# A three-stage kernel on one core: the second network's split weights are stored in its first group and read back in its last two, and waits at phase changes are made finer

**Profiler page.** How to read it: one execution, slowest core, us unless ns; L and a number is a source line. 1 busy time by engine, 2 the same in 40 slices (tenths; PEclk the granted TensorE clock), 3 DMA queues, 4 the chain that set the end, 5 groups by cost and what they waited for, 6 DMA issues and landing times. The chain is left out here.

```text
span 2016.0 us, 32386 instructions
## 1 busy us (share of the span) xinstructions
PE 1970.4 (98%) x10993; PEld 1859.5 (92%) x10993; DVE 1644.8 (82%) x2434; ACT 850.2 (42%) x1674; POOL 1533.8 (76%) x1688
## 2 busy tenths in 40 slices
PE   8999999999999999999999899999999999899999
PEld 7888898899998999999999888999999999888898
DVE  5777988878777788888878888788888888888876
ACT  5773354433443322222222566322222223467775
POOL 5658989888775788787788777588887778788662
PEclk8999999999999999999999999999999999999999
DMA  8638878888888777777778312677777788422221
GB/s 154 121 99 286 299 287 296 313 304 309 302 306 284 250 264 248 262 249 261 258 250 281 105 64 76 223 255 259 267 248 254 248 274 274 140 63 63 95 74 53
DMA packets 257870, 439.47 MB, mean 218 GB/s; under 512 B 61898, under 2 KB 127852, under 8 KB 253612
## 3 DMA queue, kind: packets, MB, share of 16 engines
q1 hardware_dynamic: 214716, 318.94, 49.4%
q10 hardware_dynamic: 42128, 116.11, 15.5%
q0 software_dynamic: 864, 2.36, 0.5%
HBM read 315.11 MB, written 122.24 MB: 217 GB/s over the span
## 5 line engine op out<-in xcount | busy, mean ns | idle before, releaser
L1083 PE MATMUL psum<-x_hi_a,w_op 128*128 128x384 f32 x1296 | 440.4, 340 | 18.4 <-DVE c L1808 11.3
L835 POOL TENSOR_TENSOR h_op<-elu_all,h_op 128x384 fp32r<-128x384 f32 x359 | 365.6, 1037 | 114.4 <-ACT h_op L1414 113.6
L1086 PE MATMUL psum<-x_hi_a,w_op 128*128 128x384 f32 x1296 | 436.5, 337 | 0.0
L1085 PE MATMUL psum<-x_lo_a,w_op 128*128 128x384 f32 x1296 | 435.7, 336 | 0.0
L1414 ACT ACTIVATE h_op<-elu_all 128x384 fp32r<-128x384 f32 x359 | 184.2, 523 | 554.1 <-POOL elu_all L830 210.7
L1715 DVE TENSOR_TENSOR xT<-psum,xT 128x768 f32<-128x768 f32 x248 | 235.0, 951 | 68.5 <-PE psum L1177 64.6
L1083 PEld LDWEIGHTS psum<-x_hi_a,w_op 128*128 128x128 f32 x1296 | 244.1, 188 | 31.2 <-DVE c L1808 15.5
L792 POOL TENSOR_TENSOR w_op<-w_raw,w_op 128x256 fp32r<-128x256 f32 x224 | 204.5, 943 | 82.2 <-ACT w_op L1372 82.1
L1157 PE MATMUL psum<-w_op,h_op 128*128 128x512 f32 x672 | 264.3, 393 | 2.0 <-DVE acc L1838 1.1
L1159 PE MATMUL psum<-w_op,h_op 128*128 128x512 f32 x672 | 263.8, 393 | 0.0
L1158 PE MATMUL psum<-w_op,h_op 128*128 128x512 f32 x672 | 263.2, 392 | 0.0
(11 more groups left out here) (169 smaller groups left out, 4301.8 us busy)
## 6 DMA issues: line engine op xcount, KB each, us to landing
w_op<-kept_w SPq DMA_DIRECT2D x256, 512.0 KB, 4.9
w_op<-kept_w SPq DMA_DIRECT2D x128, 768.0 KB, 5.7
kept_w<-w_op ACTq DMA_DIRECT2D x31, 1792.0 KB, 6.4
w_raw<-in_moe_w_dram SPq DMA_DIRECT2D x64, 512.0 KB, 4.1
kept_w<-w_op ACTq DMA_DIRECT2D x32, 768.0 KB, 6.0
kept_w<-xT ACTq DMA_DIRECT2D x48, 512.0 KB, 4.2
w_raw<-in_moe_w_in_dram SPq DMA_DIRECT2D x24, 512.0 KB, 3.4
w_raw<-in_moe_w_out_dram SPq DMA_DIRECT2D x24, 512.0 KB, 3.8
```

Source lines behind the costliest of these rows:

```text
L835: pool.tensor_tensor(lo, seven_raw(q), hi.bitcast(f32), ALU.subtract).then_inc(sevens_lo, 1)
L1083: pe.matmul(d, wh[:, w, c, :], xh[:, c, :], start=(first and c == 0), stop=False, skip_group_check=more)
L1085: pe.matmul(d, wh[:, w, c, :], xl[:, c, :], start=False, stop=False, skip_group_check=more)
L1086: mm = pe.matmul(d, wl[:, w, c, :], xh[:, c, :], start=False, stop=(c == 1), skip_group_check=more)
```

**Starting point.**

| | before |
|---|---|
| median of 3 runs | 2014.09 us (2013.49 to 2015.18) |
| the profiled execution, its own time | 2017.8 us |
| its span | 2016.0 us |
| mean granted TensorE clock | 0.991 |
| TensorE busy | 1970.4 us (98%) |
| VectorE busy | 1644.8 us (82%) |
| GpSimd busy | 1533.8 us (76%) |
| ScalarE busy | 850.2 us (42%) |
| HBM read, written | 315.11 MB, 122.24 MB |

**Computes.**

```python
x = masked_attention(q, k, v)                 # 4 batches, 8 heads, 576 tokens, head size 64 -> x is 2304 x 512
# first network ("moe"): 8 experts, w1[e] 512 x 1024, w2[e] 1024 x 512
P = sinkhorn(exp(x @ w_gate))                 # 8 rounds over 2304 x 8
y = sum(P[:, e:e+1] * (maximum(x @ w1[e], 0) @ w2[e]) for e in range(8))
# second network ("moe2"): w_in 512 x 2048, w_out 2048 x 512
h = y @ w_in
g = where(h > 0, h, exp(minimum(h, 0)) - 1)   # ELU
out = g @ w_out                               # 2304 x 512, float32
```

**Modification.**

1. The scratch tensors `kept_w1` and `kept_w2` grow by 8 units. In phase second/0, SyncE's queue stores each unit's split weights (`keep_w1`, 1792 KB, and `keep_w2`, 1024 KB).
2. In phases second/1 and second/2 (`rereads`) these are read back with `load_again_w1` and `load_again_w2`. The raw loads, the weight sums and all the splits on ScalarE, VectorE and GpSimd are left out there.
3. For the units that still own a split after a fast phase, the four sums of `make_s` are made one a unit, further ahead.
4. In the last step of a fast phase ScalarE splits x (`split_x`) before `seven_hi(u, T_T4)` and `split_w2`, not behind them; VectorE does `split_w1_a(n + 1)` before `evict_seven(u, T_T1)`, where the unit owns one.
5. Where a fast phase begins, `seven` and `seven_hi` wait for the evictions and down products that their slot needs, not for all six.
6. The first exponential of the gates and one store (`keep_s2`) change their places in ScalarE's program.

```diff
+    def rereads(n):
+        return 0 <= n < U and PHASE[n] >= 4
+
+    def keeps(n):
+        return n < U_M or PHASE[n] == 2
+
+    def kept_at(n):
+        return n - FIRST[PHASE[n]] + (U_M if PHASES[PHASE[n]][0] else 0)
...
-        def make_s_at(n):
-            return n - 8 if after_fast(n) else n - 4 if after_fast(n - 1) else n - 2
         def split_w1_at(n):
-            return n - 6 if after_fast(n) else n - 2
+            return n - 11 if after_fast(n) else n - 2
         def load_w1_at(n):
-            return n - 10 if after_fast(n) else n - 6 if after_fast(n - 1) else n - 2
+            return n - 17 if after_fast(n) else n - 11 if after_fast(n - 1) else n - 2
         def own_w1(n):
-            return 1 < n < U and not is_fast(n)
+            return 1 < n < U and not is_fast(n) and not rereads(n)
+        def own_w2(n):
+            return n < U and not is_fast(n) and not rereads(n)
+        def sums_at(u):
+            for m in range(u + 2, u + 16):
+                if own_w1(m) and after_fast(m) and 0 <= u - (m - 15) < 4:
+                    return m, u - (m - 15)
+                if own_w1(m) and after_fast(m - 1) and 0 <= u - (m - 7) < 4:
+                    return m, u - (m - 7)
+            return None, None
+        def sums_lo_at(u):
+            for m in range(u + 2, u + 11):
+                if own_w1(m) and after_fast(m) and 0 <= u - (m - 10) < 4:
+                    return m, (1, 2, 0, 3)[u - (m - 10):u - (m - 10) + 1]
+                if own_w1(m) and after_fast(m - 1) and u == m - 2:
+                    return m, (1, 2, 0, 3)
+            return None, ()
...
+            def keep_w1(n):
+                sp.wait_ge(w1_lo_a, SIXES[n] + 1)
+                sp.wait_ge(w1_lo_s, 4 * SIXES[n] + 4)
+                sp.dma_start(kept_w1[kept_at(n), :, :, :],
+                             w1_op[w1_set(n)].rearrange("p v j c f -> p v (j c f)").bitcast(f32))\
+                    .then_inc(w1_kept[kept_at(n) % 2], 16)
+            def load_again_w1(n):
+                k = kept_at(n)
+                if after_fast(n):
+                    sp.wait_ge(up_done, 7 * FIRST[PHASE[n] - 1])
+                    sp.wait_ge(w1_kept[1], 16 * (kept_before(n) // 2))
+                else:
+                    sp.wait_ge(up_done, 7 * (n - 1))
+                sp.wait_ge(w1_kept[k % 2], 16 * (k // 2 + 1))
+                sp.dma_start(w1_op[w1_set(n)].rearrange("p v j c f -> p v (j c f)").bitcast(f32),
+                             kept_w1[k, :, :, :]).then_inc(w1_again[n % 2], 16)
... 
 # SyncE's steps
+                if U_M <= u and own_w2(u):
+                    keep_w2(u)
+                if U_M <= n and own_w1(n):
+                    keep_w1(n)
+                if rereads(u + 2) and u + 2 > FIRST[4]:
+                    load_again_w1(u + 2)
+                if rereads(n):
+                    load_again_w2(n)
...
 # TensorE, p1 and down
+                elif rereads(n):
+                    pe.wait_ge(w1_again[n % 2], 16 * ((n - FIRST[4]) // 2 + 1))
...
+                    if rereads(n):
+                        pe.wait_ge(w2_again[n % 2], 16 * ((n - FIRST[4]) // 2 + 1))
+                    else:
+                        pe.wait_ge(w2_lo_s, 4 * a + 4)
...
 # TensorE, seven
                 if first_fast(n) and q < 2:
-                    pe.wait_ge(evicted, GT * SIXES[n])
+                    pe.wait_ge(evicted, GT * SIXES[n] - 2 * (1 - q))
...
 # ScalarE, seven_hi
                 if first_fast(n) and q < HSLOTS:
-                    act.wait_ge(down_done, GT * SIXES[n])
-                    act.wait_ge(evicted, GT * SIXES[n])
+                    s = (7 * b + q) % HSLOTS
+                    if s == 4 and b == 0:
+                        act.wait_ge(evicted, GT * SIXES[n])
+                    elif s < 4:
+                        act.wait_ge(down_done, GT * SIXES[n] - (1 - s % 2) * HT)
...
 # ScalarE, fast_step
-                seven_hi(u, T_T4)
-                if not is_fast(n):
-                    split_w2(n)
                 for x in x_splits(n):
                     split_x(*x)
+                seven_hi(u, T_T4)
+                if own_w2(n):
+                    split_w2(n)
...
 # VectorE, fast_step
+                if not is_fast(n) and own_w1(n + 1):
+                    split_w1_a(n + 1)
                 evict_seven(u, T_T1)
...
                     evict_seven(u, T_H12)
-                    split_w1_a(n + 1)
                     elu_lo(n, H11, elu[E11][:, :])
```

More of the change, by code:

```diff
@@ L139, in build @@
             (col <= row) & (col // PER_RES == row // PER_RES)]
-    kept_w1 = nc.dram_tensor("kept_w1", (U_M, P, 2, 7 * 2 * P), f32).ap()
-    kept_w2 = nc.dram_tensor("kept_w2", (U_M, P, 2, 7 * W2_BLK), f32).ap()
+    kept_w1 = nc.dram_tensor("kept_w1", (U_M + U_F, P, 2, 7 * 2 * P), f32).ap()
+    kept_w2 = nc.dram_tensor("kept_w2", (U_M + U_F, P, 2, 7 * W2_BLK), f32).ap()
     kept_gate = nc.dram_tensor("kept_gate", (TT * (E + 1), P), f32).ap()
@@ L380, in build @@
         w2_kept = [sem(f"w2_kept_{s}") for s in range(2)]
+        w1_again = [sem(f"w1_again_{s}") for s in range(2)]
+        w2_again = [sem(f"w2_again_{s}") for s in range(2)]
         s2_made = sem("s2_made")
@@ L516, in build, with kept_before @@
         GATE_B = TT * (E + 1) - GATE_A
-        def make_s_at(n):
-            return n - 8 if after_fast(n) else n - 4 if after_fast(n - 1) else n - 2
         def split_w1_at(n):
-            return n - 6 if after_fast(n) else n - 2
+            return n - 11 if after_fast(n) else n - 2
         def load_w1_at(n):
-            return n - 10 if after_fast(n) else n - 6 if after_fast(n - 1) else n - 2
+            return n - 17 if after_fast(n) else n - 11 if after_fast(n - 1) else n - 2
         def own_w1(n):
-            return 1 < n < U and not is_fast(n)
+            return 1 < n < U and not is_fast(n) and not rereads(n)
[15 more added lines that the diff above has]
+            return None, ()
+        def kept_before(n):
+            return U_M if PHASE[n] < 3 else U_M + U_F
         def combine_at(u):
@@ L576, in keep_gates, with keep_w2, load_again_w2 @@
                 sp.dma_start(kept_gate[GATE_A:GATE_A + GATE_B, :], logits_t[0:GATE_B, 1, :]).then_inc(gate_kept, 16)
+            def keep_w1(n):
[4 more added lines that the diff above has]
+                    .then_inc(w1_kept[kept_at(n) % 2], 16)
+            def keep_w2(n):
+                sp.wait_ge(w2_lo_s, 4 * SIXES[n] + 4)
+                sp.dma_start(kept_w2[kept_at(n), :, :, 0:4 * W2_BLK],
+                             w2_op[:, n % 2, :, :, :].rearrange("p v i d -> p v (i d)").bitcast(f32))\
+                    .then_inc(w2_kept[kept_at(n) % 2], 16)
+            def load_again_w1(n):
[8 more added lines that the diff above has]
+                             kept_w1[k, :, :, :]).then_inc(w1_again[n % 2], 16)
+            def load_again_w2(n):
+                k = kept_at(n)
+                if after_fast(n):
+                    sp.wait_ge(seven_done, 7 * (SEVENS[n] - 1) + W2_FREE[0])
+                elif after_fast(n - 1):
+                    sp.wait_ge(seven_done, 7 * SEVENS[n])
+                else:
+                    sp.wait_ge(down_done, GT * (SIXES[n] - 1))
+                sp.wait_ge(w2_kept[k % 2], 16 * (k // 2 + 1))
+                sp.dma_start(w2_op[:, n % 2, :, :, :].rearrange("p v i d -> p v (i d)").bitcast(f32),
+                             kept_w2[k, :, :, 0:4 * W2_BLK]).then_inc(w2_again[n % 2], 16)
             def load_gates(n):
@@ L594, in load_back_w1 @@
                     sp.wait_ge(up_done, 7 * (n - 1))
-                    sp.wait_ge(w1_kept[w1_set(n)], 16 * (U_M // 2))
+                    sp.wait_ge(w1_kept[0], 16 * (kept_before(n) // 2))
                 else:
@@ L605, in load_back_w2 @@
                     sp.wait_ge(down_done, GT * (SIXES[n] - (1 if j == 0 else 0)))
-                    sp.wait_ge(w2_kept[0 if j == 0 else 1], 16 * (U_M // 2))
+                    sp.wait_ge(w2_kept[0 if j == 0 else 1], 16 * (kept_before(n) // 2))
                 else:
@@ L682, in _ @@
                     keep_gates()
-                if U_M <= n < U and not is_fast(n) and not after_fast(n):
+                if U_M <= n and own_w2(n) and not after_fast(n):
                     load_w2(n)
+                if U_M <= u and own_w2(u):
[6 more added lines that the diff above has]
+                    load_again_w2(n)
                 if first_fast(n + 1):
@@ L697, in _ @@
                     load_back_w2(n, 2)
-                for m in range(u + 3, u + 11):
+                for m in range(u + 3, u + 18):
                     if own_w1(m) and is_fast(m - 2) and load_w1_at(m) == u:
                         load_w1(m)
+                if u + 5 == FIRST[4]:
+                    load_again_w1(u + 5)
                 if own_w1(u + 4) and after_fast(u + 4):
@@ L860, in fast_step @@
                 seven_lo(u, T_T4)
-                if not is_fast(n):
+                if own_w2(n):
                     split_w2_lo(n)
```

(41 more changed lines are left out.)

**Outcome.** Faster: a run takes 1.2% less time than it did.

| | before | after |
|---|---|---|
| median (runs) | 2014.05 us (4) | 1988.88 us (4), 1987.36 to 1991.58 |
| ratio to before | | 0.9877, 95% interval 0.9862 to 0.9893 |
| the profiled execution, its own time | 2017.8 us | 1991.58 us |
| its span | 2016.0 us | 1989.8 us |

The account below looks back on a forecast made before the run. TensorE, busy for 98% of the span, was taken to set the time, so only its stalls and the clock lost behind them could be won. The terms 7 + 4 + 2 + 1 - 1 gave 13 us, so 2001 us, range 1994 to 2009.

Parts of the forecast that it names:

- The finer waits are worth at most 1 us: Where the fast phases begin: waiting only for needed evictions and down products wins at most 1 us, as TensorE hardly waits.
- The read-back, "7 us": From the beginning of second/1: taking the weight splits off VectorE and GpSimd shortens TensorE's waits for c12, winning 7 us.
- 4 and 2 us: TensorE's u3 stall: splitting x ahead of ScalarE's wait for GpSimd wins 4 us at second/1, 2 us at second/0.
- Loss from 2.8 MB more a unit, 1 us: Stores in second/0 and later read-backs of about 2.8 MB per unit cost 1 us; DMA engines are 20% to 24% busy.
- The forecast way to the other side: SyncE's in-order queue holds loads behind a store's wait; each of 24 units stalls TensorE half a us, giving 2020 us.

**Why the prediction was wrong.**

The forecast was 2001 us (1994 to 2009), 13 us won; measured were 1988.9 us and 25.2 us won. The direction and most mechanisms were right, the size was half. The main causes of the outcome, each by the time lost with that part alone put back: the read-back of split weights in second/1 and second/2, 10.3 us; the earlier exponential of the gates, 5.0 us; ScalarE's split of x ahead of its wait for GpSimd, 5.0 us; the finer waits where a fast phase begins, 3.9 us. Together 24.2 of 25.2 us. Each difference is uncertain by some 4 us, since two ratios to the kernel before go into it and the interval of each is about 0.16%, or 3 us, to either side; by these ratios the four are 10.5, 5.2, 5.2 and 5.6 us. So for the two smallest parts the medians alone settle little, and that the sum fits so well is partly luck. The traces, paired by the starts of TensorE's groups of products, say 9.3, 5.6, 3.9 and 3.2 us, or 22.0 of the 24.0 us that the change won there behind the attention. Stretches of unchanged code differed between paired traces by up to 1.5 us.

- **The step that failed: the exponential had no term in the sum.** The diff moved the first exponential of the gates ahead of ScalarE's weight splits, and the prediction put nothing for it in its sum, without a reason. In the trace before, VectorE waited 5.8 us for it, TensorE stalled 2.1 and 1.1 us, and the clock was 0.74 over 10 us. With this move alone made in the kernel before, the time fell by 4.9 us; with it put back in the changed kernel the time rose by 5.0 us. Of the 12 us by which the forecast missed, 5.0 are this term, 3.3 the read-back, 2.9 the finer waits and 1 a loss that did not come; the split of x took 1 us off, and the last us is not assigned. One look at VectorE's longest waits in the unit where the line stands would have priced it.
- **"The finer waits are worth at most 1 us, TensorE hardly waits there."** Mis-sized. Where the second fast phase begins TensorE stalled 0.4, 1.1 and 0.5 us before the change and not at all after it. With the coarse waits put back the three stalls were there again, the kernel took 3.9 us more, and 2.7 us of it stand at this place in the paired traces. ScalarE's first high part of that phase had been held 9.2 us, last by an eviction that its slot doesn't need; it is held 3.2 us with the finer waits. At the first fast phase TensorE stalls 1.1 us in all with the change as before it, and no gain is shown.
- **The read-back, "7 us".** The reason was right: VectorE is the limit in second/1, its splits go away, and TensorE's wait for c12, the last sum that VectorE makes in a unit, falls from 6.4 to 2.0 us. The stretches before gave 6.5 us for the first 40 us and 3 us for the rest, so 9.5 us, and the sum then took 7 without a reason. With the read-back left out the kernel took 10.3 us more. In this the prediction had left out a part: without the read-back the stall for u3 where second/1 begins, 1.4 us with the whole change, is 2.8 us.
- **TensorE's stall for the sum u3 where a phase of the second network begins, "4 and 2 us" for making the high part of x earlier.** Right in reason. The stall fell from 3.6 to 1.4 us at second/1 and to 2.8 us at second/0. With the split of x put back behind ScalarE's wait it was 2.3 and 3.5 us, and 5.0 us were lost (2.3 and 1.6 us in the paired traces), against 6 forecast. At second/0 VectorE's weight split now stands ahead of u3. It was put at 1.2 us; VectorE has two instructions of 1.26 and 1.23 us for it there, which took 0.68 and 0.42 us at their old place:

```profile
1120.78 1.26 DVE L1759 TENSOR_TENSOR w_op<-w_raw,w_op 128x512 fp32r<-128x512 f32 x1
1121.96 1.23 DVE L1762 TENSOR_TENSOR w_op<-w_raw,w_op 128x256 fp32r<-128x256 f32 x1
```
- **"Loss from 2.8 MB more a unit, 1 us."** None is seen. In second/1 and second/2 TensorE is left with the stall of 1.4 us for u3, one of 2.0 us for c12 and 0.6 us at the end, none put down to a DMA. Second/0, with the stores, is 2.3 us shorter than before. The forecast way to the other side, a queue of transfers that holds each unit up, did not occur.

The range was too narrow for a sum that left a changed line unpriced. Not isolated were the spread sums, the new place of one store and VectorE's order in the last fast step. One gain is not among the four parts. Just ahead of second/0 and of second/1 TensorE waited 1.1 us for an eviction by VectorE; 0.3 us are left, and 0.7 us are won at each place. The four kernels that have one part put back (the read-back, the split of x, the exponential, the coarse waits) win the same, so none of these parts does it alone; which of the lines not isolated does stays open. Beyond it, a gain and a loss in one stretch could hide each other. Of the 26.2 us between the two traces, 2.2 us arise in the attention part, whose code is unchanged.

**What to carry to other kernels.**

Give every moved line a term, even a zero, and take it from the waits of the engine that reads what the line writes: one small instruction behind others in a program order cost 5.0 us here, as much as any part but the read-back. When TensorE is busy for 98% of the span, sum its short stalls where a phase begins and add the clock lost behind them. Results that serve several phases can be cheaper read back than made anew, even at 2.8 MB instead of 1 MB a unit, where the DMA engines have room and the vector engines have not: their busy share in the first 40 us of second/1 rose from 0.24 to 0.39, and TensorE waited for none of the transfers there.

**What the runs showed of the hardware.**

**VectorE is slowed by GpSimd, for some instructions only.** VectorE and GpSimd in the changed kernel at the beginning of second/1 (start, duration, shapes):

```profile
1743.90 2.02 POOL L926 TENSOR_TENSOR xT<-acc,xT 128x768 f32<-128x768 f32 x1
1746.00 2.03 POOL L926 TENSOR_TENSOR xT<-xT,acc 128x768 f32<-128x768 f32 x1
```
```profile
1744.16 0.55 DVE L1893 TENSOR_TENSOR c<-psum,c 128x384 f32<-128x384 f32 x1
1744.63 1.71 DVE L1862 SCALAR_TENSOR_TENSOR h_op<-c,h_op 128x384 fp32r<-128x384 f32 x1
1746.26 0.54 DVE L1871 TENSOR_TENSOR c<-psum,c 128x384 f32<-128x384 f32 x1
1746.73 1.71 DVE L1857 SCALAR_TENSOR_TENSOR c<-c,elu_all 128x384 f32<-128x384 f32 x1
```

The two instructions that read both inputs from SBUF take 1.71 us and end 0.4 us behind GpSimd's. The two that read one input from PSUM take 0.55 us beside the same GpSimd work. The Trainium skill (SBUF — State Buffer, "SBUF: two separate sides") says that a VectorE instruction with two SBUF inputs and a GpSimd instruction that reads SBUF lock each other out for a whole instruction. The trace agrees: 1.71 us, of which some 1.3 us are wait. It can be a second, unforecast part of the read-back's gain. The low part of H11 in 1760 to 1960 us, before, after, and with the read-back left out (shortest/median/longest ns):

```profile
L1777 DVE SCALAR_TENSOR_TENSOR h_op<-elu_all,h_op x12: 662/988/2195, 1773.0 to 1953.0; 128x384 fp32r<-128x384 f32 x12
```
```profile
L1862 DVE SCALAR_TENSOR_TENSOR h_op<-elu_all,h_op x13: 557/559/656, 1771.7 to 1957.7; 128x384 fp32r<-128x384 f32 x13
```
```profile
L1862 DVE SCALAR_TENSOR_TENSOR h_op<-elu_all,h_op x12: 558/907/2002, 1773.8 to 1948.5; 128x384 fp32r<-128x384 f32 x12
```

With GpSimd's splits gone the same instruction has a median of 559 instead of 988 ns, and of 907 ns where they are put back. How much of the 10.3 us is due to this, and how much to the 1.2 us a unit of VectorE's own splits, was not separated.

**The clock behind a stall is not the same each time.** Where second/0 begins, the changed kernel and the one with the read-back left out run the same code, and both show a stall of 2.8 us for u3. The first then has a granted clock of 0.96 over 40 us, a mix of 1.2 and 2.4 GHz. The second, in the same stretch, has:

```profile
1125.00:1165.00 40.00, 36.84 (x186) 33.37 (x187) 32.63 (x53) 25.71 (x51) 30.32 (x37) 1.00 0.67 258
```

It gains 1.1 us on the first there. In the kernel with the exponential put back, again with the same code and the stall of 2.8 us, the clock is 0.91 in this stretch, and it loses 0.9 us on the first. A stall's price with the clock is therefore a range.
